# Merged scan stage with the next chunk's fore half turned between row groups, and squares made on GpSimd

**Profiler page.** How to read it: one execution, slowest core, us unless ns; L and a number is a source line. 1 busy time by engine, 2 the same in 40 slices (tenths; PEclk the granted TensorE clock), 3 DMA queues, 4 the chain that set the end, 5 groups by cost and what they waited for, 6 DMA issues and landing times.

```text
span 1360.7 us, 28183 instructions
## 1 busy us (share of the span) xinstructions
PE 1251.6 (92%) x9337; PEld 1172.4 (86%) x9339; DVE 806.6 (59%) x2130; ACT 738.8 (54%) x1364; POOL 383.2 (28%) x531
## 2 busy tenths in 40 slices
PE   4777688976999999999999998899999999999997
PEld 4766567853999999999999997899999999999996
DVE  6889877777566566656666667444355434335332
ACT  7988636651566576757676675343344434334332
POOL 0111100001544444444444432122222222222222
PEclk9898866669999999999999999899999999999999
DMA  7888522201222222222232211722133313111111
GB/s 234 266 283 265 176 90 69 88 32 50 66 90 71 79 71 75 75 75 75 71 108 78 75 43 49 208 61 93 46 96 105 93 61 107 43 46 38 45 40 46
DMA packets 81197, 128.58 MB, mean 94 GB/s; under 512 B 7910, under 2 KB 64111, under 8 KB 81104
## 3 DMA queue, kind: packets, MB, share of 16 engines
q1 hardware_dynamic: 62448, 74.10, 17.5%
q0 software_dynamic: 18384, 53.02, 12.3%
q10 hardware_dynamic: 272, 0.26, 0.1%
HBM read 94.09 MB, written 35.10 MB: 95 GB/s over the span
## 4 chain that ended last, share of the span: by engine, by line
PE 79%; DVE 8%; issue 3%; DMA 2%; ACT 1%; SPq 0%; POOL 0%; DVEq 0%; POOLq 0%; ACTq 0%
PE ps L1018 12%; PE ps L1022 11%; PE ps L1019 11%; PE ps L1057 11%; PE ps L1041 6%; PE ps L1043 6%; PE ps L1042 6%; PE ps L1056 5%; PE ps L1004 3%; PE ps L911 3%; DVE arena L1349 2%; PE ps L898 2%; PE ps L852 1%; PE ps L844 1%; PE ps L835 1%
## 5 line engine op out<-in xcount | busy, mean ns | idle before, releaser
L1018 PE MATMUL ps<-xTh,w1h 128*128 128x256 f32 x1312 | 376.3, 287 | 4.9 <-issue 3.4
L1022 PE MATMUL ps<-xTl,w1h 128*128 128x256 f32 x1312 | 372.9, 284 | 0.2 <-DVE xTl L1569 0.2
L1019 PE MATMUL ps<-xTh,w1l 128*128 128x256 f32 x1312 | 372.7, 284 | 0.0
L1684 DVE SCALAR_TENSOR_TENSOR hidl<-ps,hidh 128x512 fp32r<-128x512 f32 x328 | 225.7, 691 | 227.4 <-ACT hidh L711 226.1
L711 ACT ACTIVATE hidh<-ps 128x512 fp32r<-128x512 f32 x328 | 195.0, 596 | 246.2 <-PE ps L1022 246.2
L1018 PEld LDWEIGHTS ps<-xTh,w1h 128*128 128x128 f32 x1312 | 252.4, 192 | 5.9 <-issue 3.8
L1019 PEld LDWEIGHTS ps<-xTh,w1l 128*128 128x128 f32 x1312 | 252.7, 193 | 1.7
L1022 PEld LDWEIGHTS ps<-xTl,w1h 128*128 128x128 f32 x1312 | 252.9, 193 | 0.6 <-DVE xTl L1569 0.6
L1057 PE MATMUL ps<-w2hl,hidh 128*128 128x512 f32 x672 | 239.0, 399 | 1.4 <-DVE hidl L1684 1.4
L1041 PE MATMUL ps<-w2hl,hidh 128*128 128x264 f32 x640 | 185.1, 289 | 0.0
L1043 PE MATMUL ps<-w2hl,hidl 128*128 128x264 f32 x640 | 182.1, 284 | 0.0
(11 more groups left out here) (309 smaller groups left out, 2049.8 us busy)
## 6 DMA issues: line engine op xcount, KB each, us to landing
w1st<-in_moe_w_dram SPq DMA_DIRECT2D x20, 1024.0 KB, 5.2
w2room<-in_moe_w_dram SPq DMA_DIRECT2D x19, 1024.0 KB, 5.8
xrow<-y_rows POOLq DMA_DIRECT2D x43, 258.0 KB, 3.1
arena<-in_r_gate_dram SPq DMA_DIRECT2D x19, 512.0 KB, 4.5
arena<-in_i_gate_dram SPq DMA_DIRECT2D x19, 512.0 KB, 5.5
arena<-in_x_dram SPq DMA_DIRECT2D x19, 512.0 KB, 6.3
h_rows<-w2room POOLq DMA_DIRECT2D x18, 512.0 KB, 4.2
y_rows<-arena SPq DMA_DIRECT2D x7, 258.0 KB, 7.0
```

The lines of the kernel that those rows point to most:

```text
L1018: pe.matmul(o, wh, xTh[:, hf, :], start=(hf == 0), stop=False)
L1019: pe.matmul(o, wl, xTh[:, hf, :], start=False, stop=False)
L1022: mm = pe.matmul(o, wh, xTl[:, hf, :], start=False, stop=(hf == HB - 1))
L1684: dve.scalar_tensor_tensor(out=hidl[:, 2 * fp:2 * fp + 2, :].rearrange("p c t -> p (c t)"), in0=bank(fp), scalar=0.0, in1=hidh[:, 2 * fp:2 ...
```

**Starting point.**

| what | value |
|---|---|
| median time | 1358.64 us |
| profiled execution: its own time / its span | 1362.19 us / 1360.7 us |
| busy in the span: TensorE, VectorE, ScalarE, GpSimd | 92%, 59%, 54%, 28% |
| from 60 to 100 us of the span: TensorE, VectorE, ScalarE busy | 29.79, 35.25, 34.63 us of 40 |
| same stretch: share of the 16 DMA engines busy, bytes moved | 0.87, 275 GB/s |
| same stretch: granted TensorE clock, share of full speed | 0.88 |

**Computes.**

```python
log_a = 8.0 * sigmoid(r_gate) * log(clip(sigmoid(a_param), 1e-6, 1 - 1e-6))
a_t = exp(log_a)
norm = sqrt(maximum(1.0 - a_t * a_t, 1e-6))
x_gated = norm * sigmoid(i_gate) * x
for t in range(S):
    h = a_t[:, t] * h + x_gated[:, t]
    y[:, t] = h
# x = y as (10112, 256); logits = x @ w_gate (256 x 8); then
# balanced routing to 8 experts (256 -> 1024 -> 256), argmax routing to 8 more experts
```

**Modification.** The row loads give each partition consecutive tokens (4 rows of 1 KB in one piece), and TensorE writes the turned columns 4 apart in PSUM to restore the order; each of r, i, x has its own semaphore. ScalarE's tanh passes take both channel blocks at once, from PSUM banks laid side by side. The square of the fore half moves to GpSimd; `bound` is gone: the root takes 0.25 as its bias, and `scan_input` applies the floor with a max. TensorE turns the next chunk's fore half between row groups 2 and 3 of six. Each chunk's rows are stored in one DMA with 1 KB rows instead of two with 512 B rows. The small constants are loaded through ScalarE's queue. The last chunk's root, input and scans are cut into two halves, and its groups into five.

```diff
@@ loads (SyncE)
-                    for k, a in enumerate((r_f, i_f, x_f)):
+                    for k, (a, loaded) in enumerate(((r_f, r_loaded), (i_f, i_loaded), (x_f, x_loaded))):
                         sp.dma_start(rows_in[:, j, k, 0:n, :],
-                                     a[ds(s * CW + j * LW, n * P), :].rearrange("(t p) d -> p t d", p=P)
-                                     ).then_inc(rows_loaded[j], 16)
+                                     a[ds(s * CW + j * LW, n * P), :].rearrange("(p t) d -> p t d", p=P)
+                                     ).then_inc(loaded[j], 16)
@@ GpSimd
             def stage(s, par, tiles):
+                pool.wait_ge(decay_done, units_before(s) + HB)
+                pool.tensor_tensor(q_sb[:, par, :, 0:LW], a_sb[:, par, :, 0:LW], a_sb[:, par, :, 0:LW], ALU.mult
+                                   ).then_inc(fore_squared, 1)
                 if not (isinstance(s, int) and s == 0):
                     store_rows(s - 1, CHUNK)
@@ store_rows
-                for hf in range(HB):
-                    pool.wait_ge(row_copied, GROUPS * s + GROUPS // HB * (hf + 1) + 2)
-                    pool.dma_start(h_rows[ds(s * CW, tiles * P), hf * P:(hf + 1) * P].rearrange(
-                        "(t p) c -> p t c", p=P), rowbuf[:, 0:tiles, hf, 0:P]).then_inc(rows_stored[hf], 16)
+                    pool.wait_ge(row_copied, GROUPS * (s + 1) + 2)
+                pool.dma_start(h_rows[ds(s * CW, tiles * P), :].rearrange("(t p) c -> p t c", p=P),
+                               stored_rows[:, 0:tiles, :]).then_inc(rows_stored, 16)
@@ ScalarE, one half of a chunk
-                for hf in range(HB):
-                    act.activation(th_r[hf][:, 0:w], bank(3 * hf)[:, 0:w], ACT.Tanh, scale=0.5).then_inc(r_free, 1)
...
-                    act.activation(q_sb[:, par, hf, c0:c0 + w], a_sb[:, par, hf, c0:c0 + w], ACT.Square
-                                   ).then_inc(square_done, 1)
+                act.wait_ge(r_T, u + HB)
+                act.activation(decay, banks[:, 0:2, 0:w], ACT.Tanh, scale=0.5).then_inc(r_free, HB)
+                act.wait_ge(i_T, u + HB)
+                act.wait_ge(x_free, u + HB)
+                act.activation(th_i[:, :, 0:w], banks[:, 2:4, 0:w], ACT.Tanh, scale=0.5).then_inc(i_free, HB)
+                act.wait_ge(r_free, u + 2 * HB)
+                for hf in range(HB):
+                    act.activation(decay[:, hf, :], decay[:, hf, :], ACT.Exp,
                                    bias=ap_sb[:, 4, hf:hf + 1], scale=ap_sb[:, 4, hf:hf + 1]).then_inc(decay_done, 1)
+                if j > 0:
+                    act.wait_ge(decay_done, u + HB)
+                    act.activation(q_sb[:, par, :, c0:c0 + w], decay, ACT.Square).then_inc(square_done, 1)
@@ root
-                act.activation(q_sb[:, par, :, 0:w], q_sb[:, par, :, 0:w], ACT.Sqrt, scale=-0.25
-                               ).then_inc(n_done, 1)
+                act.activation(q_sb[:, par, :, c0:c0 + w], q_sb[:, par, :, c0:c0 + w], ACT.Sqrt,
+                               bias=quarter[:, 0:1], scale=-0.25).then_inc(n_done, 1)
@@ TensorE
+                        turned = bank(2 * a + hf)[:, 0:n * P].rearrange("c (p t) -> c t p", t=n)
+                        for t in range(n):
+                            mm = pe.transpose(turned[:, t, :], rows_in[:, j, a, t, hf * P:(hf + 1) * P], ident[:, :])
...
-                for j, n in loads(tiles):
-                    for hf in range(HB):
-                        turn_inputs(s, j, n, hf)
+                (j0, n0), (j1, n1) = loads(tiles)
+                if isinstance(s, int) and s == 0:
+                    turn_inputs(s, j0, n0)
+                turn_inputs(s, j1, n1)
                 if not (isinstance(s, int) and s == 0):
-                    rows_and_logits(s - 1, CHUNK, 0, GROUPS)
+                    rows_and_logits(s - 1, CHUNK, 0, 2)
+                if not (isinstance(s, int) and s == NS - 1):
+                    turn_inputs(s + 1, j0, LOAD)
+                if not (isinstance(s, int) and s == 0):
+                    rows_and_logits(s - 1, CHUNK, 2, GROUPS)
@@ VectorE
-                dve.tensor_scalar(q_sb[:, par, :, c0:c0 + w], q_sb[:, par, :, c0:c0 + w], 1.0, -1e-6,
-                                  ALU.subtract, ALU.min).then_inc(q_done, 1)
...
-                dve.tensor_tensor(gx_sb[:, par, :, 0:w], gx_sb[:, par, :, 0:w], q_sb[:, par, :, 0:w],
-                                  ALU.mult).then_inc(input_done, 1)
+                dve.scalar_tensor_tensor(out=gx_sb[:, par, :, 0:w], in0=q_sb[:, par, :, 0:w], scalar=LEAST_NORM,
+                                         in1=gx_sb[:, par, :, 0:w], op0=ALU.max, op1=ALU.mult
+                                         ).then_inc(input_done, 1)
...
-                bound(s, par, j0, n0)
                 if earlier:
-                    copy_rows(s - 1, CHUNK, 0, 1)
-                bound(s, par, j1, n1)
-                if earlier:
-                    copy_rows(s - 1, CHUNK, 1, GROUPS)
+                    copy_rows(s - 1, CHUNK, 0, GROUPS)
                     logits(s - 1, CHUNK)
...
+            last_part(j0, n0)
+            last_copies(0, 2)
+            last_part(j1, n1)
+            last_copies(2, len(LAST_GROUPS))
```

More of the change, by code:

```diff
@@ L370, in gated_scan_two_moes @@
         assert all(len(row_groups(t)) == GROUPS for t in tiles_of)
+        LAST_TILES = tiles_of[-1]
+        LAST_GROUPS = [((0, 0), (0, 1), (0, 2)), ((1, 0), (1, 1), (1, 2)), ((0, 3), (0, 4), (0, 5)),
+                       ((1, 3), (1, 4), (1, 5)), ((0, 6), (1, 6))]
+        assert LAST_TILES == 7 and LOAD == 4
         def units_before(s):
@@ L641, in half @@
[L641 to L644 removed]
+                u = units_before(s) + j * HB
+                decay = a_sb[:, par, :, c0:c0 + w]
+                act.wait_ge(r_T, u + HB)
+                act.activation(decay, banks[:, 0:2, 0:w], ACT.Tanh, scale=0.5).then_inc(r_free, HB)
@@ L646, in stage, with root @@
+            def root(par, c0, w, fore, hind):
+                act.wait_ge(fore_squared, fore)
+                act.wait_ge(square_done, hind)
+                act.activation(q_sb[:, par, :, c0:c0 + w], q_sb[:, par, :, c0:c0 + w], ACT.Sqrt,
+                               bias=quarter[:, 0:1], scale=-0.25).then_inc(n_done, 1)
             def stage(s, par, tiles):
@@ L650, in stage @@
                     half(s, par, j, n)
-                w = tiles * P
-                act.wait_ge(q_done, 2 * (s + 1))
-                act.activation(q_sb[:, par, :, 0:w], q_sb[:, par, :, 0:w], ACT.Sqrt, scale=-0.25
-                               ).then_inc(n_done, 1)
+                if isinstance(s, int) and s == NS - 1:
+                    for j, n in loads(tiles):
+                        root(par, j * LW, n * P, s + 1, s + j)
+                else:
+                    root(par, 0, CW, s + 1, s + 1)
             chunks(act, stage)
@@ L825, in _, with turn_inputs @@
             pe.wait_ge(consts_ready, 1)
[L827 to L837, removed]
+            def turn_inputs(s, j, n):
+                k = 1 if isinstance(s, int) and s == 0 else s + 1
+                u = units_before(s) + j * HB
+                for a, (loaded, free, done) in enumerate(((r_loaded, r_free, r_T), (i_loaded, i_free, i_T),
+                                                          (x_loaded, x_free, x_T))):
+                    pe.wait_ge(loaded[j], 16 * k)
+                    for hf in range(HB):
+                        pe.wait_ge(free, u + hf + 1)
+                        turned = bank(2 * a + hf)[:, 0:n * P].rearrange("c (p t) -> c t p", t=n)
+                        for t in range(n):
+                            mm = pe.transpose(turned[:, t, :], rows_in[:, j, a, t, hf * P:(hf + 1) * P], ident[:, :])
+                        mm.then_inc(done, 1)
             ones4 = onesb[:, :].unsqueeze(1).to_broadcast([P, 4, P])
@@ L1281, in _, with last_part @@
-            copy_rows(NS - 1, tiles_of[-1], 0, GROUPS)
-            logits(NS - 1, tiles_of[-1])
+            def last_part(j, n):
+                s, par = NS - 1, (NS - 1) % 2
+                c0, c1 = j * LW, j * LW + n * P
+                dve.wait_ge(n_done, s + j + 1)
+                dve.wait_ge(x_free, units_before(s) + (j + 1) * HB + 2)
+                dve.scalar_tensor_tensor(out=gx_sb[:, par, :, c0:c1], in0=q_sb[:, par, :, c0:c1], scalar=LEAST_NORM,
+                                         in1=gx_sb[:, par, :, c0:c1], op0=ALU.max, op1=ALU.mult
+                                         ).then_inc(input_done, 1)
+                dve.wait_ge(input_done, s + j + 1)
+                dve.wait_ge(scan_done, 2 * (s + j) + 2)
+                if j == 0:
+                    dve.wait_ge(row_T, GROUPS * s)
+                for hf in range(HB):
+                    dve.tensor_tensor_scan(h_sb[:, hf, c0:c1], a_sb[:, par, hf, c0:c1], gx_sb[:, par, hf, c0:c1],
+                                           h_sb[:, hf, (c0 - 1) % CW:(c0 - 1) % CW + 1], ALU.mult, ALU.add
```

(12 more changed lines are left out.)

81 lines of the change are left out of this document (43 added, 38 removed).

**Predicted.** VectorE was taken to bound the scan stage. Savings of 9 us over ten chunks, 2 us at the start and about 1 us in the last chunk gave 1358.6 - 12 = 1346.6 us; predicted 1346.5, between 1338 and 1355.

**After the run.** The edit cost 1.3% of the run time.

The changed kernel took 1379.02 us (median of 6 executions) against 1358.74 us before. The ratio is 1.013, 95% interval 1.0108 to 1.0153: slower by 1.3%, where 0.9% faster was forecast. One execution of the six took 3572.63 us and is left out of the ratio; the other five lie in two groups, 1372.24 to 1374.77 and 1383.27 to 1383.99 us, and the profile shown is of the second group. I did not find what parts the two.

What follows compares the result with a forecast made beforehand.

Steps and rivals of the forecast that it cites:

- first part: VectorE's chunk from the multiply by the root to the end of the gates: unchanged at 9.5 us.
- second part: VectorE's chunk behind the gates, to the next multiply: 5.5 us before, some 4.6 us after the change.
- VectorE sets the period, the bounds are on its path: Scan stage: VectorE, not ScalarE, sets the 15.0 us a chunk; its two bounds go, 1.2 us.
- the net 0.9: Scan stage: 0.9 us saved a chunk, to 14.1 us; over ten chunks 9 us.
- The turns between the groups: Behind the gates: four groups of six row products, 3.5 us, follow the last x turn, which waits for the gates.
- TensorE's speed was taken as given: Behind the gates, TensorE sets the pace; its row products cost 0.15 us apiece.
- GpSimd's square beside VectorE: Scan stage rival: shared memory access holds VectorE 2.3 us a chunk, period 16.4, about 1369 us; any slower outcome 0.05.
- The start: Kernel start: ScalarE waits 3.83 us for the first turned r; earlier loads and r's own semaphore give 2 us.
- The last chunk: End of the scan stage: cutting the last chunk gives about 1 us.
- Row loads, columns 4 apart: Loads and turns: longer pieces should help the DMA engines; columns 4 apart in PSUM could cost TensorE time, unsized.
- a quicker pace still fits the DMA engines: Middle of the scan stage: DMA engines are 0.87 busy, and a 7% quicker pace just fits.

Runs made afterwards that it cites:

- the fastest kernel: Changed kernel with constants first, square on ScalarE, last chunk whole and only the r turns between row groups 2 and 3; 1346.5 us, ratio 0.9902.

**Why the prediction was wrong.**

The change was forecast to bring 12 us, to 1346.6 us, mainly by leaving out VectorE's two bounds a chunk. It lost 20 us instead. The main cause is that two other parts of it each put about 1.5 us a chunk onto VectorE's path, and the bounds took off only 1.2 to 1.4: the next fore half's turns ahead of row group 3, behind which TensorE ran at a lower clock, and GpSimd's square. With both undone, and the constants loaded first, the kernel took 1350.6 us (ratio 0.9927, interval 0.9907 to 0.9948).

The forecast split VectorE's chunk in two: from the multiply to the end of the gates, and from there to the next multiply. In means of nine chunks:

| | first part, us | second part, us | period, us |
|---|---|---|---|
| forecast | 9.5 | 4.6 | 14.1 |
| changed kernel | 10.76 | 6.12 | 16.88 |
| without the GpSimd square | 9.48 | 6.06 | 15.54 |
| without the new order | 10.26 | 5.14 | 15.40 |
| without both | 9.48 | 4.47 | 13.95 |

Both terms failed in the changed kernel, the first by GpSimd's square and the second by the order, and both were near the mark once these were gone.

**VectorE sets the period, the bounds are on its path: right.** Leaving the bounds out of the kernel before lowered the period from 15.36 to 14.17 us and the time to 1354.7 us. The forecast took the period before as 15.0 us, from the table loads; VectorE's multiplies are 15.36 us apart, and the bounds' gain alone was 1.19 us, not the net 0.9.

**The turns between the groups: the step that failed.** The forecast had the part behind the gates take 4.6 us: the last x turn ends, and four groups follow at 0.15 us a product. It sized the groups a little high (24 products, 3.5 us; they hold 20, in 2.73 us) and left out what stands ahead of them. TensorE works its list in order: the hind half's r, i and x turns, groups 1 and 2, then all 24 turns of the next fore half, then groups 3 to 6. It stops at the hind x turns, which wait for VectorE's gates, so 8 turns, 2 groups and 24 turns all follow that wait, ready or not. Before, the 24 turns ran from 85.7 us on while VectorE was at its multiply, in a gap that the new order leaves empty: TensorE then waited 2.96 us for the gates, in the changed kernel 5.81 us in one chunk, and VectorE waited 3.12 us for group 3. Putting the 24 turns between the groups of the fastest kernel raised its period from 13.92 to 16.04 us and its time from 1346.5 to 1367.1 us, with no GpSimd product in it. With only the 8 r turns there, nothing was lost.

**TensorE's speed was taken as given, and that was most of it.** The forecast costed TensorE's instructions at the 0.15 us of a stretch with a granted clock of 1.00. Behind the wait of 5.81 us it ran at 0.50, that is 1.2 of 2.4 GHz: 8 turns took 1.94 us instead of 1.16, two groups 2.93 us instead of 1.56, 2.15 us more together. Over the nine chunks of the changed kernel the two groups took 1.56 to 2.93 us, and VectorE's part behind the gates 5.06 us with the quickest and 7.42 us with the slowest.

Two readings price this. Filling the 4.5 us wait with unread products held the clock at 1.00 and brought the kernel with the order alone from 1367.1 to 1359.3 us (ratios to the kernel before 1.0043 and 1.0002). Its chunks were 14.3 us long where the filling ended in time, against 16.5 in the same chunks without filling and 14.0 with only 8 turns between the groups; the three between them, in which the filling outlasted the wait, were 16.0 to 16.3. With the order kept and only GpSimd's square undone, the first three periods, in which TensorE ran at full speed by itself, were 14.1 to 14.6 us, and the next five, with the slow groups, 16.1 to 17.1. So where the filling ended in time, about 2.2 us of the order's price a chunk was the clock behind the wait, and 0.3 us the 24 turns themselves; both are differences between single profiled executions. In the changed kernel filling brought no gain (1382.8 and 1383.6 us): with 20 products it ended up to 2.2 us too early in most chunks, with 28 it ran past the gates in every second one. Why a given chunk gets the lower clock is not settled: other batches ran slow behind a wait of 1.88 us and at full speed behind 2.56.

**GpSimd's square beside VectorE: named, but given too small a chance.** The way it costs was right, its size too high (2.3 us a chunk assumed; 1.34 and 1.45 us measured by taking it out, with and without the new order, the first in an execution quicker than its median), and the time that this way gave, 1369 us, was on the right side and 10 us short. I had left it to a rival that, with every other slower way, had a chance of 5%, without asking what VectorE does in that stretch: a masking of 2 elements and a scan. An unread product of that size added to a kernel without the costly parts cost 11.4 us (1362.0 against 1350.6) and 1.15 us a chunk, so nothing has to depend on the product: 0.69 us were the longer scans, and 0.46 us came behind the gates, where TensorE's last four groups ran slow in more chunks. In the changed kernel it fell on the masking in five of six places, which took 1.86 us or more instead of 0.22 and ended with the product; where it fell on a scan, the scan took 2.74 to 4.04 us instead of 2.35. The Trainium skill, page "SBUF — State Buffer", section "Who interferes with whom", says that VectorE and GpSimd share one pair of ports, that a VectorE instruction with two SBUF inputs, or one in a two-port mode, contends with a GpSimd instruction reading SBUF, and it calls this an exclusive lock, in which whoever issues first blocks the other. The traces agree: the scan, with two inputs in SBUF, and the masking, with one tensor in SBUF, were held, and the gates, with one of two inputs in PSUM, took the same 1.26 us a pair under a product (a pair at 103.28 us under one from 102.83 to 105.06). Which of the page's two cases the masking is, no run here shows.

**The start: wrong in sign.** I forecast 2 us gained, because rows are issued first and r has a semaphore of its own. But ScalarE works in order too, and its list begins with a wait for the last constant; sent beside 3 MB of rows on another queue, it landed at 11.67 us instead of 5.62. The first multiply came at 30.53 us instead of 25.01. In the kernel before, this move alone cost 0.17%. With the constants first in the changed kernel it came at 25.34 us, no gain; with the costly parts also out, at 23.50 to 24.20 us, 0.8 to 1.5 us earlier than before.

**The last chunk: wrong in sign.** Halving it was to bring 1 us. It took 13.55 us instead of 11.68. Put back whole, in a kernel without the costly parts, it took 11.46 instead of 12.78. One visible part is a wait of 1.57 us of its first copy for the chunk-wide store issued just before.

**Row loads, columns 4 apart: no cost, no gain.** Put into the kernel before by themselves they moved nothing (ratio 0.9999, interval 0.9989 to 1.0010). From 20 to 160 us of the kernel before, no wait of VectorE ended with a DMA and only 4.8 us of TensorE's did. That a quicker pace still fits the DMA engines was right: with the bounds left out and the old loads they were 0.92 busy from 60 to 100 us, at a period of 14.17 us.

Still open are the two groups of execution times of the changed kernel, 10 us apart. The number of chunks in which TensorE gets the lower clock is a candidate, at some 2 us each (the kernel with the square undone had three quick chunks in its profiled execution, 5 us under the other three), but no profile of the quicker group was taken. Open too is why the time after the scan stage varies by up to 8 us between profiled executions.

**What to carry to other kernels.**

When work is moved in an engine's list, write the list out from the last wait on the bounding engine's result onward, and add up everything between that wait and the instruction the bounding engine needs next; work whose inputs are ready is not done if it stands behind a wait. Move into a gap only as much as fits into it: 8 turns fitted, 24 cost 20 us. Look also at the gap that the work leaves behind, and at the granted clock of what follows it: a price per instruction read at full clock doubled here behind an emptied gap. Fill such a gap only to its end; filling that outlasted it gave back what the clock had gained. Give an idle engine a product only after looking at which instructions of its neighbour it runs beside, and keep small constants ahead of large loads even if that delays the loads.

**What the runs showed of the hardware that was not expected.**

- A VectorE instruction on 2 elements took 1.86 us beside a GpSimd product of 128 x 1024 f32, ending with it, while VectorE instructions with one input in PSUM ran at their usual 1.26 us a pair beside a product of that size. GpSimd's product took 1.88 us at the least and 3.94 at the most in the changed kernel; one of 3.82 us began 0.2 us behind a VectorE scan of 2.35 us and ended 1.7 us after it, so it seems to be held as well.
- The same 20 matrix instructions took 2.93 us or 3.7 to 4.3 us (granted clock 1.00 and 0.62 in the two whose clock was read) in chunks of one kernel. The slow ones came in one chunk of nine without a GpSimd product, in six with a product of 512 columns and in five with one of 1024, behind waits of 1.88 to 3.39 us, while others behind 2.53 and 2.56 us were quick. The length of the wait just before them did not decide it.
- With the same instruction order, periods of 14.1 to 14.6 us at full clock turned into 16.1 to 17.1 us within one execution, and stayed there for five periods.
- Turned columns written 4 apart in PSUM took TensorE no longer than adjacent ones (306 ns mean in both kernels).
